# Slot tokens picked on chip, and a weight load tied to a gather, at the seam between a dense layer and routed experts

## The chip, the cores and the metric

The kernel runs on one core of one Trainium2 chip. The core has five engines that run their own instruction queues and meet through semaphores: TensorE (PE: matmuls, into PSUM), VectorE (DVE), ScalarE (ACT), GpSimd (POOL) and SyncE (SP, which here only issues DMAs). POOL also issues DMAs, the indirect ones among them: a gather reads rows whose numbers stand in a tile, a scatter writes such rows. The metric is the device time of one execution in microseconds. The kernel before took 1300.22 us, the median of three runs (1298.81 to 1301.62).

## The reference

Three stages follow each other, all in fp32. N = 4 x 576 = 2304 tokens of 512 numbers.

```python
# attention: 4 batches x 8 heads, 576 positions, head size 64
scores = q @ k.T / 8
mask = scores >= (32nd largest of each row)
x = softmax(where(mask, scores, -1e9)) @ v          # -> [2304, 512]
# dense layer, 512 -> 2048 -> 512
h = x @ w_in
x = (h * cos(h)) @ w_out
# routed experts: 8 of them, 512 -> 1024 -> 512, one per token
logits = x @ w_gate
e_idx = argmax(logits, axis=1)
gate_w = softmax(logits)[e_idx]
eom = sigmoid(x @ w_output_gate)
for e in range(8):
    mask = e_idx == e
    out[mask] = gate_w[mask] * eom[mask, e] * (relu(x[mask] @ w1[e]) @ w2[e])
```

## The kernel before

The 2304 tokens are 18 tiles of 128. Attention runs in 72 steps, and the dense layer's work on tiles 0 to 15 is woven into those steps. Tiles 16 and 17 (`LAST`) are left over and go through the dense layer alone at the end, in pieces named `late_hidden`, `late_outputs` and so on. All instructions are written out by hand, per engine, in program order; there is no scheduler. Each engine's order is the order of the code, and the waits are semaphore waits in front of single instructions.

Then come the routed experts. The tokens of each expert are dealt into *slots* of 128; there are 25 slots (`SLOTS`), and each belongs to one expert. Which token lies in which slot is only known once all tokens have been gated, so the result of the dense layer is also stored to DRAM (`y_rows`), and a table in DRAM (`slot_table`) gets, for every token, one row with its number and its weight. The expert with the most tokens among tiles 0 to 15 (`EARLY`) is the *lead* expert; slots 0 and 1 are its first 256 early tokens, so these two slots need not know the last two tiles.

One slot on PE (`slot`) is: the first product with w1 in two halves (8 matmuls of 512 columns, `first_product`), two turns of the relu'd hidden values (`turn_hidden`), the second product with w2 (8 matmuls, `second_product`), and between them the turn of the *next* slot's gathered tokens (`transpose_x`). In fp32 the trace records each of these matmuls twice, so "x8" in a row is four of them. DVE copies the turned tokens to SBUF (`copy_xT`), ACT does the relu and the scaling of the result (`scale_y`), and POOL does, per slot, a small load of the slot's ids from the table (`load_ids`), the gather of the token rows (`gather`) and the scatter of the result (`scatter`).

What the change touches lies at the seam between the two stages:

- DVE works out every early token's row in the table (`place(early)`). For slot 0 it compares each token's place with the 128 places of the slot (a one-hot of 128 x 16 x 128), multiplies it by the token numbers and reduces over the 16 tiles (L833 to L836). PE sums the result over the partitions with a matmul of one column (L1090), DVE turns that into `lead_ids` (L839), and POOL gathers slot 0's tokens by them (L450), among its 18 writes of table rows (`write_table`, L426; 9 of them ahead of the gather).
- Slot 1's tokens come the longer way: the 16 early tiles' table rows have to land in DRAM (`table_written`), then POOL loads the ids of slots 1 and 0 from the table (L459), and then gathers by them (L464). Only after that does it write the last two tiles' rows.
- PE ends the dense layer with the second half of tile 17's output, the gates of tile 16, the turn of tile 17's rows and the gates of tile 17; then it turns slot 0's tokens (L1111) and begins slot 0 (L1123). Behind the first half of slot 0's first product stand five small matmuls that count the last two tiles' tokens (`late_counts`).
- From these counts DVE gets the rows of the last two tiles (`late_rows`), and, behind the copy of slot 1's turned tokens, shares the slots out (`share_slots`); `addr_ready` then lets POOL load slot 2's ids.
- Expert weights lie in two halves of one SBUF tile, 4 MB each. SP loads the lead expert's weights when it is known, and the second expert's (`load_expert(expert_at(1), 1)`) as soon as the lead's are there and the dense layer's weights are no longer needed. The lead expert has slots 0 to 2, so the second expert's weights are wanted at slot 3.

Of the kernel before, what the change touches and what calls it, by code (L numbers as in the profile page):

```python
# [13 lines left out]
P = 128  # L14
# [120 lines left out]
def build(nc, q_tiles, q_mixed, k_T, v_blocks, w_in, w_out, w_gate, w_ogate, w1, w2, out):  # L135
# [4 lines left out]
    with ctx:  # L140
        def sb(name, shape, dt=F32, stack=ctx):
            return stack.enter_context(nc.sbuf_tensor(name, shape, dt))
# [54 lines left out]
        lead_pos = sb("lead_places", [P, EARLY])  # L197
        lead_ids = sb("lead_ids", [P, 1], I32)
# [31 lines left out]
        LTOK = sb("lead_tokens", [P, P], stack=rt)  # L230
# [29 lines left out]
        def _(sp):  # L260
# [44 lines left out]
            def expert_at(place):  # L305
                return sp.value_load(order_i[0:1, bass.ds(place, 1)], min_val=0, max_val=E - 1)
# [22 lines left out]
            sp.wait_ge(s["dense_filled"], y_fill(NT - 1))  # L329
            load_expert(expert_at(1), 1)  # L330
# [12 lines left out]
        def _(pool):  # L343
# [101 lines left out]
            for t in range(2, 9):  # L445
                write_table(t)
            pool.wait_ge(s["lead_ids_ready"], 1)
            for i in range(2):
                pool.wait_ge(y_stored[i], 16 * (EARLY // 2))
            pool.indirect_dma_start(  # L450
                out=XG[:, 0, :], out_offset=None, in_=y_dram[0:EARLY * P, :],
                in_offset=bass.IndirectOffsetOnAxis(ap=lead_ids[:, 0:1], axis=0),
                bounds_check=EARLY * P - 1, oob_is_err=False).then_inc(gathered[0], 16)
            for t in range(9, EARLY):
                write_table(t)
# [5 lines left out]
            def gather(sl, a, turn, tokens=N):  # L461
                pool.wait_ge(ids_loaded[a], turn * 16 + 16)
                wait(pool, s["xgT_filled"], sl - 3, carry)
                pool.indirect_dma_start(  # L464
                    out=XG[:, a, :], out_offset=None, in_=y_dram[0:tokens, :],
                    in_offset=bass.IndirectOffsetOnAxis(ap=TB[:, a, 0:1], axis=0),
                    bounds_check=tokens - 1, oob_is_err=False).then_inc(gathered[a], 16)
# [39 lines left out]
        def _(act):  # L507
# [184 lines left out]
        def _(dve):  # L692
# [113 lines left out]
            while sh < EARLY:  # L806
# [23 lines left out]
            link(V.scalar_tensor_tensor(out=lead_pos[:], in0=lead[:, 2:3].to_broadcast([P, EARLY]), scalar=-float(CAP), in1=col[:, 7, early],  # L830
                                        op0=ALU.mult, op1=ALU.add))
            by_place = [P, EARLY, P]
            link(V.tensor_tensor(LOH[:], lead_pos[:].unsqueeze(2).to_broadcast(by_place),  # L833
                                 place_r[:].unsqueeze(1).to_broadcast(by_place), ALU.is_equal))
            link(V.tensor_tensor(LOH[:], LOH[:], token[:].unsqueeze(2).to_broadcast(by_place), ALU.mult))
            V.tensor_reduce(LTOK[:], LOH[:].rearrange("p t r -> p r t"), AX.X, ALU.add).then_inc(s["lead_picked"], 1)  # L836
            link(V.tensor_tensor(offset[:], counted, base[:], ALU.add))
            dve.wait_ge(s["lead_summed"], 1)
            V.tensor_scalar(lead_ids[:], SPB[:, 0, 256:257], float(NOBODY), None, ALU.add).then_inc(s["lead_ids_ready"], 1)  # L839
# [69 lines left out]
        def _(pe):  # L909
# [141 lines left out]

            for st in range(LOOP):
# [36 lines left out]
            pe.wait_ge(s["lead_picked"], 1)  # L1089
            MM(SPB[:, 0, 256:257], LTOK[:], ones[:, 0:1], start=True, stop=True).then_inc(s["lead_summed"], 1)  # L1090
# [3 lines left out]
            turn_rows(17)  # L1094
            gates(17)
# [10 lines left out]

            def transpose_x(sl, a2, turn):
                pe.wait_ge(gathered[a2], turn * 16 + 16)
                wait(pe, s["xgT_copied"], sl)
                for kd in range(KD):  # L1110
                    last = TR(SPB[:, 2, kd * P:(kd + 1) * P], XG[:, a2, kd * P:(kd + 1) * P], ident[:])  # L1111
                last.then_inc(s["xgT_filled"], 1)
# [49 lines left out]
            transpose_x(0, 0, 0)  # L1162
# [59 lines left out]
```

## Time and profile before

| What | Value |
|---|---|
| median of 3 runs | 1300.22 us |
| the profiled execution's own time | 1300.39 us |
| its span, first to last instruction | 1298.3 us |
| mean granted TensorE clock | 0.98 of full |
| PE busy / DVE / ACT / POOL | 1214.8 / 854.0 / 620.1 / 558.2 us |
| chain that ended last: PE / DVE | 67% / 17% |
| PE busy between 897 and 927 us | 22.89 of 30.00 us, clock 0.83 |
| PE busy between 880 and 897 us | 16.85 of 17.00 us, clock 1.00 |

The span is from the first to the last instruction of one profiled execution, and the device time lies 2.1 us above it. A row of the timeline gives the start of an instruction (or of several alike), how long it was busy, engine, line, operation and tiles; the bracket at the end is how long the engine had been idle and what it had waited for. The ends of matmuls are modelled, so neighbours overlap by a little. The granted clock is the share of TensorE's full 2.4 GHz: 0.5 is 1.2 GHz. The landing of a DMA is counted from the start of its issue to the semaphore's rise.

### The profile page before, as it was taken

The page shows a single profiled execution, that of the slowest core. Times are in us where ns is not written, and L with a number is a line of the kernel's source. Part 1 is how long each engine was busy: PE and PEld are TensorE (multiplying, and loading weights), DVE is VectorE, ACT ScalarE, POOL GpSimd, SP SyncE. Part 2 cuts the span into 40 slices and gives each one's busy share as a digit, 9 for nine tenths or more (in the row PEclk, how much of TensorE's full clock was granted, in tenths as well). Part 3 has the DMA queues.
Part 4 walks back from the last instruction along what each step waited for, and adds up shares of the span by engine and source line. Part 5 has one row for each costly group of instructions (what it writes and reads, how often), then busy time and mean ns, then how long its engine had stood idle before and what let it go on. Part 6 is the DMA issues. An engine that isn't in the chain of part 4 may idle for free.

```text
span 1298.3 us, 17520 instructions
## 1 busy us (share of the span) xinstructions
PE 1214.8 (94%) x5748; PEld 778.2 (60%) x5749; DVE 854.0 (66%) x1716; ACT 620.1 (48%) x1032; POOL 558.2 (43%) x625
## 2 busy tenths in 40 slices
PE   2668999999999999999999999998899999999996
PEld 1446758758658568578687586684444444444443
DVE  7999998898999999989989989063311111111110
ACT  3455775875766867767758667350011111111110
POOL 2444664564655755735647646226211111111120
PEclk9987999999999999999999999998999999999998
DMA  9000011100011000010100000007241344414000
GB/s 353 17 9 17 10 49 38 29 9 17 19 38 49 19 25 2 17 46 21 57 17 9 9 9 1 17 7 218 82 164 52 144 160 162 143 34 156 21 2 0
DMA packets 31626, 73.03 MB, mean 56 GB/s; under 512 B 5658, under 2 KB 5658, under 8 KB 31040
## 3 DMA queue, kind: packets, MB, share of 16 engines
q1 hardware_dynamic: 25984, 62.43, 13.9%
q0 software_dynamic: 5568, 9.65, 2.4%
q8 instruction: 41, 0.67, 0.2%
q14 instruction: 33, 0.27, 0.1%
HBM read 64.55 MB, written 11.45 MB: 59 GB/s over the span
## 4 chain that ended last, share of the span: by engine, by line
PE 67%; DVE 17%; issue 6%; POOL 5%; ACT 3%; DMA 1%; POOLq 0%; SPq 0%; ACTq 0%
PE dense_banks L1142 13%; PE score_banks L1123 13%; PE dense_banks L986 11%; PE dense_banks L997 10%; DVE tops L707 8%; DVE scores_left L709 7%; PE score_banks L936 4%; PE small_banks L975 4%; PE score_banks L948 3%; PE score_banks L1038 1%; POOL slot_table L426 1%; PE small_banks L1022 1%; PE small_banks L970 1%; POOL h_T L409 1%; POOL probs L399 1%
## 5 line engine op out<-in xcount | busy, mean ns | idle before, releaser
L707 DVE MAX8 tops<-scores_left 128x8 f32<-128x576 f32 x432 | 304.3, 745 | 0.0
L389 POOL TENSOR_TENSOR probs<-scores,probs 128x576 f32<-128x576 f32 x144 | 216.9, 1528 | 65.4 <-ACT probs L518 64.8
L997 PE MATMUL dense_banks<-weights,h_T 128*128 128x512 f32 x512 | 234.9, 602 | 10.3 <-POOL h_T L409 10.3
L986 PE MATMUL dense_banks<-x_T,weights 128*128 128x256 f32 x1024 | 234.9, 382 | 0.0
L709 DVE MATCH_REPLACE8 scores_left<-tops,scores_left 128x576 f32<-128x576 f32 x288 | 211.4, 741 | 0.0
L986 PEld LDWEIGHTS dense_banks<-x_T,weights 128*128 128x128 f32 x1024 | 190.1, 190 | 34.8 <-issue 11.1
L1142 PE MATMUL dense_banks<-weights,expert_h_T 128*128 (+1 forms) x400 | 184.8, 595 | 0.0
L1123 PE MATMUL score_banks<-weights,x_gathered_T 128*128 (+1 forms) x400 | 182.6, 599 | 0.9 <-DVE x_gathered_T L889 0.9
L997 PEld LDWEIGHTS dense_banks<-weights,h_T 128*128 128x128 f32 x512 | 93.0, 191 | 114.4 <-issue 95.8
L707 DVE MAX8 tops<-scores 128x8 f32<-128x576 f32 x144 | 101.4, 745 | 45.9 <-ACT scores L532 45.9
L894 DVE COPY expert_h_T<-dense_banks 128x512 f32<-128x512 f32 x25 | 17.3, 691 | 171.8 <-PE dense_banks L1133 171.8
L1123 PEld LDWEIGHTS score_banks<-weights,x_gathered_T 128*128 128x128 f32 x400 | 74.8, 193 | 85.4 <-issue 85.4
L518 ACT ACTIVATE probs<-scores,top_consts 128x576 f32<-128x576 f32 x144 | 103.6, 768 | 42.7 <-POOL top_consts L382 42.7
L1142 PEld LDWEIGHTS dense_banks<-weights,expert_h_T 128*128 128x128 f32 x400 | 72.7, 192 | 72.8 <-issue 72.8
L382 POOL TENSOR_TENSOR top_consts<-tops,top_factors 128x4 f32<-128x4 f32 x72 | 27.4, 381 | 203.3 <-DVE tops L707 203.3
L526 ACT ACTIVATE probs<-probs,top_consts 128x576 f32<-128x576 f32 x144 | 110.5, 770 | 1.1 <-POOL probs L389 0.9
L399 POOL TENSOR_SCALAR probs<-probs,reciprocals 128x576 f32<-128x576 f32 x144 | 105.3, 742 | 5.5 <-DVE reciprocals L714 5.4
L532 ACT COPY scores<-score_banks 128x1152 f32<-128x1152 f32 x72 | 80.5, 1118 | 55.1 <-PE score_banks L936 45.6
L471 POOL DMA_INDIRECT out<-expert_y,slot_rows x25 | 25.7, 1030 | 186.3 <-ACT expert_y L678 186.0
L936 PE MATMUL score_banks<-k_T,q_T 64*128 64x288 f32 x512 | 91.4, 481 | 15.3 <-ACT scores L532 10.6
L709 DVE MATCH_REPLACE8 scores_left<-tops,scores 128x576 f32<-128x576 f32 x144 | 105.7, 740 | 0.0
L678 ACT ACTIVATE expert_y<-dense_banks,slot_rows 128x512 f32<-128x512 f32 x25 | 17.2, 687 | 184.1 <-PE dense_banks L1142 184.1
(181 smaller groups left out, 1471.2 us busy)
## 6 DMA issues: line engine op xcount, KB each, us to landing
weights<-in_moe_w SPq DMA_DIRECT2D x16, 2048.0 KB, 13.5
k_T<-in_k_T SPq DMA_DIRECT2D x16, 320.0 KB, 3.1
v_rows<-in_v_blocks SPq DMA_DIRECT2D x16, 320.0 KB, 3.2
y_rows<-y_rows_sb SPq DMA_DIRECT2D x18, 256.0 KB, 2.0
q_T<-in_q_tiles SPq DMA_DIRECT2D x16, 256.0 KB, 3.0
weights<-in_moe_w_in SPq DMA_DIRECT2D x1, 4096.0 KB, 16.9
weights<-in_moe_w_out SPq DMA_DIRECT2D x1, 4096.0 KB, 24.5
q_T_blocks<-in_q_mixed SPq DMA_DIRECT2D x2, 512.0 KB, 3.8
```

Source lines behind the costliest of these rows:

```text
L389: nc.gpsimd.tensor_tensor(ex, SS[:, u % 3, i, :], ex, ALU.subtract).then_inc(s["masked_done"], 1)
L399: nc.gpsimd.tensor_scalar(EX[:, u % 3, i * S:(i + 1) * S], EX[:, u % 3, i * S:(i + 1) * S], RD[:, u % 2, i:i + 1], 1.0, ALU.mult, ALU.mult ...
L518: nc.scalar.activation(EX[:, a, i * S:(i + 1) * S], SS[:, u % 3, i, :], ACT.Relu, bias=TC[:, a, i, 1:2], scale=-BIG).then_inc(s["below_don ...
L526: nc.scalar.activation(ex, ex, ACT.Exp, bias=TC[:, a, i, 0:1], scale=SCALE, accum_out=DEN[:, a, i:i + 1]).then_inc(s["exps_done"], 1)
L532: copy(SS[:, st % 3, :, :].rearrange("p i n -> p (i n)").rearrange("p (a n) -> p a n", a=4), SPB[:, :, 0:HALF]).then_inc(s["scores_copied" ...
L707: V.max(top, src).then_inc(s["tops_done"], 1)
L709: V.match_replace(WK[:, i, :], top, src, NEG).then_inc(s["tops_done"], 1)
L936: last = MM(SPB[:, 2 * h + g, 0:HALF], QT[a, qa, sp_.p, :], KT[a, sp_.p, (1 - h) * REM + g * HALF:(1 - h) * REM + (g + 1) * HALF], start=T ...
L986: last = MM(HO[:, f % 2, 0:BT], win[:, kd, f * P:(f + 1) * P], XT[:, m % 2, kd, :], start=kd == 0, stop=kd == KD - 1)
L997: last = MM(HO[:, t, :], HS[:, f, t * P:(t + 1) * P], wout[:, f, :], start=f == 0, stop=f == NF - 1)
L1123: last = MM(SPB[:, half, :], XGT[:, kd, :], weights(expert, kd * FE + half * 512), start=kd == 0, stop=kd == KD - 1)
L1142: last = MM(HO[:, 0, :], HT[:, f, :], weights(expert, KD * FE + f * DM), start=f == 0, stop=f == FEB - 1)
```

## The change

The tokens of slots 0 and 1 are now both found on chip. `lead_places`, `lead_ids` and `lead_tokens` become two columns wide; the one-hot, product and reduction run once for each slot (`pick_lead`), with the places lowered by 128 for slot 1. PE sums each (`lead_sum`), DVE turns each into ids (`lead_numbers`), and POOL gathers each (`gather_lead`): slot 0's after 5 table writes, slot 1's after 6 more. The ids of slots 0 and 1 are still read back from the table, for the scaling and the scatter, but after all 18 writes; ScalarE's `scale_y` of these slots now waits for them. PE turns slot 0's tokens ahead of the last tile's gates. SP waits for slot 2's gathered tokens before it loads the second expert's weights.

```diff
@@ SP
             sp.wait_ge(s["dense_filled"], y_fill(NT - 1))
+            sp.wait_ge(gathered[2], 16)
             load_expert(expert_at(1), 1)
@@ POOL
+            def gather_lead(sl):
+                pool.wait_ge(s["lead_ids_ready"], sl + 1)
+                pool.indirect_dma_start(
+                    out=XG[:, sl, :], out_offset=None, in_=y_dram[0:EARLY * P, :],
+                    in_offset=bass.IndirectOffsetOnAxis(ap=lead_ids[:, sl:sl + 1], axis=0),
+                    bounds_check=EARLY * P - 1, oob_is_err=False).then_inc(gathered[sl], 16)
...
-            pool.wait_ge(s["lead_ready"], 1)
-            pool.wait_ge(s["ids_cleared"], 1)
-            pool.wait_ge(s["table_written"], 16 * (EARLY + 1))
-            load_ids(1, 1, lead_addr)
-            load_ids(0, 0, lead_addr)
-            gather(1, 1, 0, EARLY * P)
             pool.wait_ge(s["rows_ready"], 2)
             for t in LAST:
                 write_table(t)
+            pool.wait_ge(s["table_written"], 16 * (NT + 1))
+            load_ids(0, 0, lead_addr)
+            load_ids(1, 1, lead_addr)
             pool.wait_ge(s["addr_ready"], 1)
-            pool.wait_ge(s["table_written"], 16 * (NT + 1))
@@ ACT, scale_y
-                if turn is not None:
+                if turn is None:
+                    act.wait_ge(ids_loaded[a], 16)
+                else:
                     act.wait_ge(out_stored[a2], turn * 16)
@@ DVE
+            link(V.tensor_scalar(lead_pos[:, 1, :], lead_pos[:, 0, :], -float(P), None, ALU.add))
+            def pick_lead(sl):
+                link(V.tensor_tensor(LOH[:], lead_pos[:, sl, :].unsqueeze(2).to_broadcast(by_place),
+                                     place_r[:].unsqueeze(1).to_broadcast(by_place), ALU.is_equal))
+                link(V.tensor_tensor(LOH[:], LOH[:], token[:].unsqueeze(2).to_broadcast(by_place), ALU.mult))
+                V.tensor_reduce(LTOK[:, sl, :], LOH[:].rearrange("p t r -> p r t"), AX.X, ALU.add).then_inc(s["lead_picked"], 1)
+                dve.wait_ge(s["lead_picked"], sl + 1)
+
+            def lead_numbers(sl):
+                dve.wait_ge(s["lead_summed"], sl + 1)
+                V.tensor_scalar(lead_ids[:, sl:sl + 1], SPB[:, 0, 256 + sl:257 + sl], float(NOBODY), None,
+                                ALU.add).then_inc(s["lead_ids_ready"], 1)
+            pick_lead(0)
             link(V.tensor_tensor(offset[:], counted, base[:], ALU.add))
+            lead_numbers(0)
+            pick_lead(1)
+            lead_numbers(1)
@@ PE
+            def lead_sum(sl):
+                pe.wait_ge(s["lead_picked"], sl + 1)
+                MM(SPB[:, 0, 256 + sl:257 + sl], LTOK[:, sl, :], ones[:, 0:1], start=True, stop=True).then_inc(s["lead_summed"], 1)
...
             turn_rows(17)
+            lead_sum(1)
+            transpose_x(0, 0, 0)
             gates(17)
...
-            transpose_x(0, 0, 0)
             slot(0, 0, 0, True, lead=True)
```

The order of PE's instructions between the dense layer and slot 0, before. The one-column sum (`lead_tokens`) stands once, and slot 0's turns (`x_gathered`) stand behind the last gates:

```order
L1048 MATMUL dense_banks<-weights,h_T 128x512 x24
L1090 MATMUL score_banks<-ones,lead_tokens 128x1
L1013 MATMUL small_banks<-ident,y_rows_sb 128x128 x4
L1048 MATMUL dense_banks<-weights,h_T 128x512 x8
L1022 MATMUL small_banks<-gate_weights,y_T 128x16 x4
L1013 MATMUL small_banks<-ident,y_rows_sb 128x128 x4
L1022 MATMUL small_banks<-gate_weights,y_T 128x16 x4
L1111 MATMUL score_banks<-ident,x_gathered 128x128 x4
L1123 MATMUL score_banks<-weights,x_gathered_T 128x512 x4
```

And now, PE at the same place, with the changed kernel's line numbers:

```order
L1065 MATMUL dense_banks<-weights,h_T 128x512 x24
L1071 MATMUL score_banks<-ones,lead_tokens 128x1
L1030 MATMUL small_banks<-ident,y_rows_sb 128x128 x4
L1065 MATMUL dense_banks<-weights,h_T 128x512 x8
L1039 MATMUL small_banks<-gate_weights,y_T 128x16 x4
L1030 MATMUL small_banks<-ident,y_rows_sb 128x128 x4
L1071 MATMUL score_banks<-ones,lead_tokens 128x1
L1077 MATMUL score_banks<-ident,x_gathered 128x128 x4
L1039 MATMUL small_banks<-gate_weights,y_T 128x16 x4
L1145 MATMUL score_banks<-weights,x_gathered_T 128x512 x4
```

A second one-column sum has come in behind the turn of tile 17's rows, and slot 0's four turns have moved from behind the last gates to ahead of them.

POOL's order from the table writes to the load of slot 2's ids, before, with each instruction's waits (the gather by `lead_ids` is slot 0's, that by `slot_rows` slot 1's; TENSOR_LOAD reads the row at which an ids' load begins):

```order
L426 DMA slot_table<-token_and_gate,token_dest 19712x2 x7
L450 DMA x_gathered<-y_rows,lead_ids 128x512 [waits y_stored1,y_stored0,lead_ids_ready]
L426 DMA slot_table<-token_and_gate,token_dest 19712x2 x7
L458 TENSOR_LOAD lead_table_rows [waits table_written,ids_cleared,lead_ready]
...
L459 DMA slot_rows<-slot_table 128x2
...
L464 DMA x_gathered<-y_rows,slot_rows 128x512 [waits ids_loaded1]
L426 DMA slot_table<-token_and_gate,token_dest 19712x2 [waits rows_ready]
L426 DMA slot_table<-token_and_gate,token_dest 19712x2
L458 TENSOR_LOAD slot_table_rows [waits y_stored0,y_stored1,table_written,addr_ready]
```

And now, POOL at the same place:

```order
L427 DMA slot_table<-token_and_gate,token_dest 19712x2 x3
L448 DMA x_gathered<-y_rows,lead_ids 128x512 [waits y_stored1,lead_ids_ready,y_stored0,ids_cleared]
L427 DMA slot_table<-token_and_gate,token_dest 19712x2 x6
L448 DMA x_gathered<-y_rows,lead_ids 128x512 [waits lead_ids_ready]
L427 DMA slot_table<-token_and_gate,token_dest 19712x2 x5
L427 DMA slot_table<-token_and_gate,token_dest 19712x2 [waits rows_ready]
L427 DMA slot_table<-token_and_gate,token_dest 19712x2
L466 TENSOR_LOAD lead_table_rows [waits table_written]
...
L467 DMA slot_rows<-slot_table 128x2
...
L466 TENSOR_LOAD slot_table_rows [waits y_stored1,y_stored0,addr_ready]
```

Slot 0's gather stands four writes earlier, slot 1's has left its place behind the table and stands among the writes, and the wait for the table comes once, ahead of the ids of slots 0 and 1.

## Rows read from the trace of the kernel before

**Rows 1.** Timeline of PE from slot 2 on: start, busy time, line, tiles

```profile
938.51 0.60 PE L1111 MATMUL score_banks<-ident,x_gathered 128*128 128x128 f32 x4
...
941.53 5.31 PE L1123 MATMUL score_banks<-weights,x_gathered_T 128*128 x12
946.68 0.60 PE L1133 MATMUL dense_banks<-ident,expert_h 128*128 128x128 f32 x4
...
956.58 5.31 PE L1123 MATMUL score_banks<-weights,x_gathered_T 128*128 x12
```

**Rows 2.** The same timeline, from the last gates to slot 1

```profile
897.52 1.07 PE L1022 MATMUL small_banks<-gate_weights,y_T 128*128 128x16 f32 x8 [0.67 <-ACT y_T L566]
900.98 1.11 PE L1111 MATMUL score_banks<-ident,x_gathered 128*128 128x128 f32 x4 [2.39 <-DMA x_gathered<-y_rows,lead_ids]
902.97 6.05 PE L1123 MATMUL score_banks<-weights,x_gathered_T 128*128 128x512 f32 x8 [0.87 <-DVE x_gathered_T L889]
908.86 0.28 PE L1101 MATMUL small_banks<-onehot,tri 128*128 128x8 f32 x2
...
922.07 1.12 PE L1111 MATMUL score_banks<-ident,x_gathered 128*128 128x128 f32 x4 [3.33 <-DMA x_gathered<-y_rows,slot_rows]
...
926.48 5.31 PE L1123 MATMUL score_banks<-weights,x_gathered_T 128*128 128x512 f32 x12
```

**Rows 3.** Windows of 1 us: busy time of each engine; granted clock behind POOL's

```profile
900.00:901.00 1.00, 0.02 (x1) 0.03 (x1) 0.00 (x0) 0.00 (x0) 0.74 (x1) 0.97 0.85 287
901.00:902.00 1.00, 1.00 (x4) 0.69 (x4) 0.00 (x0) 0.00 (x0) 0.96 (x1) 0.50 1.02 388
...
921.00:922.00 1.00, 0.00 (x0) 0.00 (x0) 0.00 (x0) 0.00 (x0) 0.80 (x1) 0.71 0.39 145
```

**Rows 4.** Timeline of DVE at the seam

```profile
877.55 2.29 DVE L833 TENSOR_TENSOR lead_place_onehot<-lead_places,slot_places 128x2048 f32<-128x2048 f32 x1
879.88 2.29 DVE L835 TENSOR_TENSOR lead_place_onehot<-lead_place_onehot,token_numbers 128x2048 f32<-128x2048 f32 x1
882.20 3.70 DVE L836 TENSOR_REDUCE lead_tokens<-lead_place_onehot 128x128 f32<-128x2048 f32 x1
...
888.26 0.16 DVE L839 TENSOR_SCALAR lead_ids<-score_banks 128x1 int32<-128x1 f32 x1 [2.28 <-PE score_banks L1090]
...
911.69 0.17 DVE L791 CAST token_dest<-col 128x2 int32<-128x2 f32 x1
...
923.22 0.69 DVE L889 COPY x_gathered_T<-score_banks 128x512 f32<-128x512 f32 x1 [6.33 <-PE score_banks L1111]
```

**Rows 5.** Timeline of POOL at the seam

```profile
877.73 3.09 POOL L426 DMA_INDIRECT slot_table<-token_and_gate,token_dest  x1 [8.54 <-DVE token_dest L791]
...
889.55 0.96 POOL L426 DMA_INDIRECT slot_table<-token_and_gate,token_dest  x1 [0.30 <-issue]
...
894.61 1.05 POOL L450 DMA_INDIRECT x_gathered<-y_rows,lead_ids  x1 [0.30 <-issue]
...
915.78 0.59 POOL L459 DMA_DIRECT2D slot_rows<-slot_table  x1 [11.25 <-issue]
...
931.64 0.57 POOL L459 DMA_DIRECT2D slot_rows<-slot_table  x1 [9.47 <-issue]
...
934.40 1.05 POOL L464 DMA_INDIRECT x_gathered<-y_rows,slot_rows  x1 [1.03 <-DMA slot_rows<-slot_table]
```

**Rows 6.** Line 464, the slots' gathers (25): from issue to landing

```profile
DMA to landing us min/median/max: 2.1/3.4/4.6
```

**Rows 7.** Line 426, the table's writes (18): from issue to landing

```profile
DMA to landing us min/median/max: 2.9/5.9/10.6
```

**Rows 8.** Timeline of SP's DMA queue: loads of the second and third expert

```profile
897.85 0.45 SPq L303 DMA_DIRECT2D weights<-in_moe_w  x1
957.64 0.38 SPq L302 DMA_DIRECT2D weights<-in_moe_w  x1
```

**Rows 9.** Line 303, second halves of the experts' weights (8): issue to landing

```profile
DMA to landing us min/median/max: 13.5/13.8/19.5
```

More of the change, by code:

```diff
@@ L196, in build @@
         place_r = sb("slot_places", [P, P])
-        lead_pos = sb("lead_places", [P, EARLY])
-        lead_ids = sb("lead_ids", [P, 1], I32)
+        lead_pos = sb("lead_places", [P, 2, EARLY])
+        lead_ids = sb("lead_ids", [P, 2], I32)
         slot_e = sb("slot_expert_id", [P, SLOTS + 2])
@@ L229, in build @@
         LOH = sb("lead_place_onehot", [P, EARLY, P], stack=rt)
-        LTOK = sb("lead_tokens", [P, P], stack=rt)
+        LTOK = sb("lead_tokens", [P, 2, P], stack=rt)
         SP = ctx.enter_context(nc.psum_tensor("score_banks", [P, 4 * 512], F32))
@@ L444, in _ @@
             late_product(LAST[1], 3)
-            for t in range(2, 9):
+            def gather_lead(sl):
[4 more added lines that the diff above has]
+                    bounds_check=EARLY * P - 1, oob_is_err=False).then_inc(gathered[sl], 16)
+            for t in range(2, 5):
                 write_table(t)
-            pool.wait_ge(s["lead_ids_ready"], 1)
+            pool.wait_ge(s["ids_cleared"], 1)
             for i in range(2):
                 pool.wait_ge(y_stored[i], 16 * (EARLY // 2))
[L450 to L454, printed above, removed]
+            gather_lead(0)
+            for t in range(5, 11):
+                write_table(t)
+            gather_lead(1)
+            for t in range(11, EARLY):
                 write_table(t)
@@ L459, in load_ids, with gather @@
                 pool.dma_start(TB[:, a, :], table[bass.ds(row, P), :]).then_inc(ids_loaded[a], 16)
-            def gather(sl, a, turn, tokens=N):
+            def gather(sl, a, turn):
                 pool.wait_ge(ids_loaded[a], turn * 16 + 16)
@@ L464, in gather @@
                 pool.indirect_dma_start(
-                    out=XG[:, a, :], out_offset=None, in_=y_dram[0:tokens, :],
+                    out=XG[:, a, :], out_offset=None, in_=y_dram,
                     in_offset=bass.IndirectOffsetOnAxis(ap=TB[:, a, 0:1], axis=0),
-                    bounds_check=tokens - 1, oob_is_err=False).then_inc(gathered[a], 16)
+                    bounds_check=N - 1, oob_is_err=False).then_inc(gathered[a], 16)
             def scatter(sl, a, a2):
@@ L829, in _ @@
             place(early)
-            link(V.scalar_tensor_tensor(out=lead_pos[:], in0=lead[:, 2:3].to_broadcast([P, EARLY]), scalar=-float(CAP), in1=col[:, 7, early],
+            link(V.scalar_tensor_tensor(out=lead_pos[:, 0, :], in0=lead[:, 2:3].to_broadcast([P, EARLY]), scalar=-float(CAP), in1=col[:, 7, early],
                                         op0=ALU.mult, op1=ALU.add))
+            link(V.tensor_scalar(lead_pos[:, 1, :], lead_pos[:, 0, :], -float(P), None, ALU.add))
             by_place = [P, EARLY, P]
[L833 to L836, printed above, removed]
+            def pick_lead(sl):
[9 more added lines that the diff above has]
+            pick_lead(0)
             link(V.tensor_tensor(offset[:], counted, base[:], ALU.add))
-            dve.wait_ge(s["lead_summed"], 1)
-            V.tensor_scalar(lead_ids[:], SPB[:, 0, 256:257], float(NOBODY), None, ALU.add).then_inc(s["lead_ids_ready"], 1)
+            lead_numbers(0)
+            pick_lead(1)
+            lead_numbers(1)
             def late_rows():
@@ L1050, in late_outputs, with transpose_x @@
                     last.then_inc(s["dense_filled"], 1)
+            def lead_sum(sl):
+                pe.wait_ge(s["lead_picked"], sl + 1)
+                MM(SPB[:, 0, 256 + sl:257 + sl], LTOK[:, sl, :], ones[:, 0:1], start=True, stop=True).then_inc(s["lead_summed"], 1)
+            def transpose_x(sl, a2, turn):
+                pe.wait_ge(gathered[a2], turn * 16 + 16)
+                wait(pe, s["xgT_copied"], sl)
+                for kd in range(KD):
+                    last = TR(SPB[:, 2, kd * P:(kd + 1) * P], XG[:, a2, kd * P:(kd + 1) * P], ident[:])
+                last.then_inc(s["xgT_filled"], 1)
             for st in range(LOOP):
@@ L1088, in _ @@
             late_outputs(17, 0)
-            pe.wait_ge(s["lead_picked"], 1)
-            MM(SPB[:, 0, 256:257], LTOK[:], ones[:, 0:1], start=True, stop=True).then_inc(s["lead_summed"], 1)
+            lead_sum(0)
             turn_rows(16)
@@ L1105, in late_counts @@
                 MM(bank[:, 2 * E:3 * E], ones[:], oh[:, 17, :], start=False, stop=True).then_inc(s["tri_done"], 1)
[L1107 to L1112, printed above, removed]
             def weights(place, at):
```

## Prediction

> **What bounds the kernel now.** I read the page first: slices, chain, groups. Attention and the dense layer fill the span up to about 840 us, and the change does not touch them. The chain that ended last runs through TensorE (PE) for most of the span; behind 927 us the expert slots repeat every 15.05 us with no wait on PE (first product of slot 2 at 941.53, of slot 3 at 956.58) [rows 1]. So whatever the change is worth lies between the last gates and slot 1, and all that comes later is carried along. I then read PE's timeline there [rows 2]. The reader should see four gaps, in the brackets at the ends of the rows. PE waits 0.67 us for ScalarE's copy before the last gates; 2.39 us for slot 0's gathered tokens; 0.87 us for VectorE's copy of the turned tokens; and 3.33 us for slot 1's tokens. Last, the granted clock [rows 3]: full until PE had been idle some 2.4 us (since 898.59, the end of the gates), half from 901 us; the second fall came inside the 3.33 us wait. So each long wait costs twice: the wait, and matmuls that then run at 1.2 instead of 2.4 GHz.
>
> **The change, term by term**, against the profiled execution's own 1300.39 us (0.17 over the median of the three runs, 1300.22).
>
> *1. Head of slot 0.* Before, PE is done with the last token tile's turning at 896.85 (the gates' start 897.52 less its 0.67 wait) and starts slot 0's product at 902.97 [rows 2]. After, the queue holds there: the second one-column sum, slot 0's four turns, the gates, the product. The sum is priced by the nearest row, a pair of 8-column matmuls, 0.28 us [rows 2]: 897.13. From the turns to the product took 1.99 us (900.98 to 902.97) with the turns at half clock; the same turns take 0.60 instead of 1.11 at full clock [rows 1], so 1.47: product at 898.6. The gates (1.07 us, lying now beside VectorE's copy) may add 0.1: 898.7. Saved: 4.3 us. The 0.67 and 0.87 waits are in this.
>
> For this the second pick on VectorE must be over when PE arrives. The first pick ran from 877.55 to 885.90 (882.20 + 3.70), 8.35 us [rows 4]. The second starts when the first numbers are written, 888.42, and ends at 896.77: just under PE's 896.85, with no cover at all. The added subtraction for the second places (0.16 us by the one-operation row at 888.26) is hidden by the 2.28 us that VectorE waits in front of that row. It also must have slot 0's tokens. GpSimd (POOL) issues that gather now in the place of the write at 889.55, four writes of 0.96 + 0.30 us earlier than 894.61 [rows 5]. Its landing took 6.4 us before (894.61 to 900.98) and takes 3.4 in the median of the slots' gathers [rows 6]: 893.0 to 895.9, ahead of 897.13 by either.
>
> *2. Half-clock product.* The first eight matmul records of slot 0 took 5.89 us (902.97 to 908.86) [rows 2]; at full clock twelve take 5.15 (941.53 to 946.68) [rows 1], eight 3.43. Without a long idle time ahead of it the clock should stay up: 2.46 us saved. The late counts that PE does next need the choice for the last two tiles, eight small operations of some 0.17 us (as the one at 911.69) [rows 4], which the 3.43 us hide.
>
> *3. Slot 1's wait.* Its gather no longer goes through the table. It is issued after six more writes, near 898.5 by the same 1.26 us each, and lands by about 905 even at 6.4 us. Slot 0's turn of those tokens would have come at 922.07 - 3.33 = 918.74 [rows 2]; it comes at 918.74 - 4.3 - 2.46 = 912.0. The 3.33 us go, with 7 us of cover.
>
> *4. The half clock behind it.* From that turn to the next slot's product took 4.41 us (922.07 to 926.48) [rows 2] against 3.02 (938.51 to 941.53) [rows 1]: 1.39 saved.
>
> Sum so far: 4.3 + 2.46 + 3.33 + 1.39 = 11.5 us; slot 1 starts at 915.0 instead of 926.48.
>
> *5. What is late next: slot 2's tokens.* The slot table cannot be made before VectorE's copy of slot 1's turned tokens, so this chain moves with the turn: turn to copy 0.64 (923.22 - 922.07, less the 0.51 of half clock), copy to gather issue 11.18 (923.22 to 934.40) [rows 4, 5], landing 3.4 (2.1 to 4.6) [rows 6]: 15.2 us, against 15.05 until PE wants them. Cost 0.2 (0 to 1.4). POOL has to be free by then. The last two tiles' rows are ready at 911.86 - 6.8 = 905.1; five early writes behind slot 1's gather keep POOL to 906.2, so its very last write starts at 907.4. A write lands 2.9 to 10.6 us after that, 5.9 in the median [rows 7]: table whole at 910.3 to 918.0. From an ids' load to the gather that waits for the ids took 2.8 us (931.64 to 934.40) [rows 5], so slot 0's ids are there at 913.1 to 920.8, and slot 2's load, due 931.64 - 923.22 = 8.42 after the copy at 912.6, is not held up before 921.0. Before, the first load stood 11.25 us [rows 5], with the table's writes landing while expert 1's weights came in (issued at 897.85 [rows 8]); these are now held back, so I take the median, ids at 916.1, and no cost. ScalarE's new wait for them stands ahead of slot 1's first relu, due at 915.0 + 3.4: the 10.6 would cost up to 2.4 us.
>
> *6. Expert 1's weights.* SyncE's new wait has the loads of all later experts queued behind it, but those wait for slots anyway. Slot 2's tokens land at 912.0 + 15.2 = 927.2; release to first issue took 1.06 us (956.58 to 957.64) [rows 1, 8], the second half goes out 0.5 later: 928.8. It lands 13.5 to 19.5 us after that, median 13.8 [rows 9]: 942.6. PE wants it at slot 3, 915.0 + 2 x 15.05 + 0.2 = 945.3. Cost nothing with 2.7 us to spare; at 19.5 it is 3.0 us of waiting and 1.4 to 2.5 of half clock. The 19.5 is the load that shared the DMA engines with the table's writes and a gather; it now shares with a gather or two and a scatter as the median ones did, so I take 13.8.
>
> Net 11.5 - 0.2 = 11.3 us: 1300.39 - 11.3 = 1289.1 on the profiled execution, 1288.9 from the median; I say 1289.0.
>
> **A rule against it.** The first table write took 3.09 us instead of 0.96, issued while VectorE ran a two-input operation (877.55 to 879.84); the next such operation, during which that write finished, took the same 2.29 us [rows 4, 5]. So here POOL waits for VectorE and not the other way. The Trainium skill (SBUF — State Buffer, Who interferes with whom) says that a VectorE instruction with two SBUF inputs and a GpSimd instruction that reads SBUF exclude each other, and that the one that starts second is blocked for the whole of the first. The trace agrees for the write and shows no case of the reverse.
>
> **Rivals.**
> - *The second pick comes late.* It runs beside POOL's writes and gather. If each of its two-input operations waits for one POOL instruction (0.96 to 1.05 us), it ends at 898.7 and PE stands 1.9 us in front of the sum, with slot 0's turns stuck behind: 1291.0, or 1293.4 if the clock falls too (2.46). For: no cover. Against: the unchanged 2.29. This is what the rule of the Trainium skill's SBUF page, named above, would do when POOL is first. Chance 0.12.
> - *The clock falls anyway*, since PE does only turns, a one-column sum and 16-column gates from the gates of tile 16 on: term 2 is lost, 1291.5. Against: before, it was still full up to 900.9 us [rows 3], after much the same small work and an idle time. Chance 0.10.
> - *Expert 1's weights are late at slot 3* by up to 3.0 us, with half clock after: 1292 to 1294.5. For: there is a load that took 19.5. Against: its company is gone. Chance 0.12.
> - *Slower: the weights' release becomes the bound.* One path, POOL's table, slot 2's ids, its gather, and then 15.3 us of weights that can't start sooner. It decides from the point where the gather lands 2.7 us later than reckoned, and eats the whole gain at 14; a table as slow as in the row of 11.25 us, with a second wait like it behind, would give about 1305. For: the load used to be issued at 897 and had 59 us to slot 3. Against: what made the table slow was that very load. Chance 0.06.
>
> **How the numbers follow.** The forecast has 0.60; its own range is 1287.3 to 1290.6 (runs of the kernel before spread by 1.4 to either side; term 5 between 0 and 1.4). The three milder rivals lie between 1291 and 1294.5 and still are faster. So the 8 in 10 range is 1287.3 to 1294.0; it leaves out the slow rival, the worst of the late weights and a little below. One measurement can tell about 0.2%, 2.6 us, from no change. Faster by more than that: the forecast, the milder rivals, less 0.06 for two of them at once with a cost I don't see: 0.88. Within: 0.06. Slower: 0.06.
>
> **What the new profile would show.** Right: no wait of PE above 0.5 us between the turn of tile 17 and slot 1's end; slot 0's first product near 898.7 and eight records in about 3.4 us; full clock from 897 to 927; slot 1's first product near 915; the load of expert 1 issued near 928 and landed before slot 3. Wrong: an idle PE in front of the second one-column sum (the pick), in front of slot 2's turns (table path), or in front of slot 3's first product (weights); a granted clock of 0.5 anywhere after 897. If slot 3 starts at 945 and the end has still not moved by 11 us, the reasoning fails in a place I have not looked at.

## The result and the profile after

The changed kernel takes 1289.70 us (median of 5 runs, 1288.21 to 1290.37) against 1300.76 for the kernel before (median of 5). The medians lie 11.1 us apart, a ratio of 0.9915; estimated from the runs the ratio is 0.9908, 95% interval 0.9896 to 0.9920. Forecast were 1289.0 and 11.3.

PE (TensorE) has no wait left at the seam. Its timeline there, in the profiled execution (1290.37 us) of the changed kernel:

```profile
897.89 0.66 PE L1030 MATMUL small_banks<-ident,y_rows_sb 128*128 128x128 f32 x4
898.41 0.38 PE L1071 MATMUL score_banks<-ones,lead_tokens 128*128 128x1 f32 x2
898.65 0.63 PE L1077 MATMUL score_banks<-ident,x_gathered 128*128 128x128 f32 x4
899.22 1.07 PE L1039 MATMUL small_banks<-gate_weights,y_T 128*128 128x16 f32 x8
900.16 3.67 PE L1145 MATMUL score_banks<-weights,x_gathered_T 128*128 128x512 f32 x8
903.67 0.28 PE L1130 MATMUL small_banks<-onehot,tri 128*128 128x8 f32 x2
...
913.39 0.60 PE L1077 MATMUL score_banks<-ident,x_gathered 128*128 128x128 f32 x4
...
916.40 5.31 PE L1145 MATMUL score_banks<-weights,x_gathered_T 128*128 128x512 f32 x12
...
928.50 0.66 PE L1077 MATMUL score_banks<-ident,x_gathered 128*128 128x128 f32 x4
...
931.57 5.31 PE L1145 MATMUL score_banks<-weights,x_gathered_T 128*128 x12
...
946.62 5.31 PE L1145 MATMUL score_banks<-weights,x_gathered_T 128*128 x12
```

No row has a bracket, where four had one in [rows 2]. To compare the two traces, count from the end of tile 17's turning: 896.85 before, 898.55 here (897.89 + 0.66).

| From the end of tile 17's turning to | before | after | saved |
|---|---|---|---|
| slot 0's first product | 6.12 | 1.61 | 4.51 |
| slot 1's first product | 29.63 | 17.85 | 11.78 |
| slot 2's first product | 44.68 | 33.02 | 11.66 |
| slot 3's first product | 59.73 | 48.07 | 11.66 |

The granted clock, in windows of the same trace (the columns as in [rows 3]), is full throughout, where it was at half twice:

```profile
900.00:901.00 1.00, 1.00 (x5) 0.62 (x5) 0.42 (x4) 0.17 (x1) 0.69 (x2) 1.00 0.00 0
...
920.00:927.00 7.00, 7.00 (x23) 3.47 (x23) 2.64 (x10) 1.19 (x2) 2.63 (x4) 1.00 0.02 2
```

The spans differ by 9.7 us only (1298.3 and 1288.6), since this execution came to the seam 1.7 us later and lost another 0.3 behind PE's last product. The 1.7 us come from far ahead of the change: they are there at 200 us already (the same turn of `probs` on PE starts at 196.21 before and at 197.92 here), and in these first 200 us the mean granted clock was 0.85 here and 0.92 in the profile of before. First the changed kernel's window, then that of the kernel before:

```profile
0.00:200.00 200.00, 146.16 (x755) 102.35 (x757) 187.79 (x393) 112.38 (x184) 98.03 (x137) 0.85 0.21 74
```

```profile
0.00:200.00 200.00, 147.17 (x760) 102.85 (x761) 188.97 (x395) 112.29 (x185) 99.49 (x138) 0.92 0.21 74
```

The second pick on VectorE (DVE), in the changed kernel's timeline:

```profile
890.03 2.28 DVE L842 TENSOR_TENSOR lead_place_onehot<-lead_places,slot_places 128x2048 f32<-128x2048 f32 x1
892.35 2.29 DVE L844 TENSOR_TENSOR lead_place_onehot<-lead_place_onehot,token_numbers 128x2048 f32<-128x2048 f32 x1
894.68 3.68 DVE L845 TENSOR_REDUCE lead_tokens<-lead_place_onehot 128x128 f32<-128x2048 f32 x1
```

It ends at 898.36, 0.2 us before PE is done with the turning. POOL's timeline shows who pays for it, and the two gathers and the ids' loads:

```profile
889.17 0.96 POOL L427 DMA_INDIRECT slot_table<-token_and_gate,token_dest  x1 [0.30 <-issue]
891.03 2.21 POOL L448 DMA_INDIRECT x_gathered<-y_rows,lead_ids  x1 [0.90 <-DVE lead_ids L850]
893.54 1.97 POOL L427 DMA_INDIRECT slot_table<-token_and_gate,token_dest  x1 [0.30 <-issue]
...
902.13 1.04 POOL L448 DMA_INDIRECT x_gathered<-y_rows,lead_ids  x1 [0.30 <-issue]
...
911.07 0.96 POOL L427 DMA_INDIRECT slot_table<-token_and_gate,token_dest  x1 [0.30 <-issue]
916.70 0.59 POOL L467 DMA_DIRECT2D slot_rows<-slot_table  x1 [4.67 <-issue]
...
925.13 1.07 POOL L472 DMA_INDIRECT x_gathered<-y_rows,slot_rows  x1 [1.07 <-DMA slot_rows<-slot_table]
```

The wait for the table fell from 11.25 us [rows 5] to 4.67. Two covers (the time by which something is ready before it is wanted) are thin. ScalarE waits for slot 0's ids and is done with them 0.55 us before slot 1's first relu, ready at 920.04 (ScalarE's timeline). And the second expert's weights (SP's timeline, then the landing of this one load of line 303) take 15.8 us from 929.81, so they are whole at 945.6. That is 1.0 us before slot 3's first product, and 0.6 before PE begins to load the weights for it (last row):

```profile
918.80 0.69 ACT L684 ACTIVATE expert_y<-dense_banks,slot_rows 128x512 f32<-128x512 f32 x1 [9.34 <-DMA slot_rows<-slot_table]
920.04 0.60 ACT L676 ACTIVATE expert_h<-score_banks 128x512 f32<-128x512 f32 x1 [0.55 <-PE score_banks L1145]
```

```profile
929.81 0.45 SPq L303 DMA_DIRECT2D weights<-in_moe_w  x1
```

```profile
DMA to landing us min/median/max: 15.8/15.8/15.8
```

```profile
946.19 0.19 PEld L1145 LDWEIGHTS score_banks<-weights,x_gathered_T 128*128 128x128 f32 x1 [0.24 <-issue]
```

### The profile page after: what moved, and what is told of

Read it like the earlier page. It is cut to its first block, busy times and chain, and to the rows that moved or that the text cites. A ratio compares the mean times of both kernels' runs of the same rounds, so it can differ in the third digit from the quotient of the medians.

```text
span 1288.6 us, 17531 instructions
## 1 busy us (share of the span) xinstructions
PE 1211.1 (94%) x5750; PEld 776.7 (60%) x5751; DVE 863.2 (67%) x1721; ACT 620.2 (48%) x1032; POOL 559.2 (43%) x625
## 4 chain that ended last, share of the span: by engine, by line
PE 71%; DVE 17%; issue 4%; ACT 3%; POOL 3%; DMA 0%; SPq 0%; ACTq 0%; POOLq 0%
PE score_banks L1145 13%; PE dense_banks L1164 13%; PE dense_banks L1003 11%; PE dense_banks L1014 10%; DVE tops L713 8%; DVE scores_left L715 7%; PE score_banks L953 4%; PE small_banks L992 4%; PE score_banks L965 3%; PE score_banks L1055 2%; PE dense_banks L1065 2%; PE small_banks L1039 1%; PE small_banks L987 1%; POOL probs L400 1%; ACT probs L522 1%
## 5 line engine op out<-in xcount | busy, mean ns | idle before, releaser
L1003 PEld LDWEIGHTS dense_banks<-x_T,weights 128*128 128x128 f32 x1024 | 190.3, 191 | 34.9 <-issue 11.1
```

The costliest lines, as they stand in the source:

```text
L1003: last = MM(HO[:, f % 2, 0:BT], win[:, kd, f * P:(f + 1) * P], XT[:, m % 2, kd, :], start=kd == 0, stop=kd == KD - 1)
```

## The experiments

All ratios are against runs of the kernel before on the same chip.

| Kernel | median us | ratio (95% interval) | waits of PE at the seam, us |
|---|---|---|---|
| changed | 1289.70 | 0.9908 (0.9896 to 0.9920) | none |
| no hold of the weights | 1292.85 | 0.9935 (0.9912 to 0.9957) | 2.9 |
| turn behind the gates | 1291.44 | 0.9928 (0.9906 to 0.9950) | 0.4, 0.9 |
| hold only, on the kernel before | 1296.11 | 0.9958 (0.9944 to 0.9972) | 0.7, 2.4, 0.9 |
| one pick | 1293.42 | 0.9940 (0.9917 to 0.9963) | 0.2, 2.8 |
| gather behind nine writes | 1298.37 | 0.9981 (0.9972 to 0.9991) | 5.9 |
| picks only | 1293.06 | 0.9936 (0.9919 to 0.9953) | 0.4, 0.9, 2.2 |
| weights released later | 1297.15 | 0.9966 (0.9955 to 0.9977) | 5.3 |
| weights released earlier | 1289.07 | 0.9913 (0.9897 to 0.9930) | none |
| pick 2.3 us longer | 1293.62 | 0.9947 (0.9930 to 0.9963) | 2.1 |
| pick 4.6 us longer | 1296.66 | 0.9967 (0.9957 to 0.9978) | 4.4 |

The intervals of no hold, turn behind the gates, one pick and picks only overlap the changed kernel's, so for these the traces carry the argument. Differences "by the medians" below are against the changed kernel's 1289.70; the kernel before took 1300.76 to 1301.42 us on the chips of the different runs, so they can be off by 0.7 us.

**No hold of the weights.**

```diff
-            sp.wait_ge(gathered[2], 16)
             load_expert(expert_at(1), 1)
```

> The changed kernel without SyncE's wait for slot 2's tokens, so the second expert's weights go out near 899 us again. My theory (the hold keeps the DMA engines clear for the table and the gathers): the table's writes land 8 to 11 us after their issue instead of about 5, the first ids' load on POOL goes out 2 to 6 us later than 916.7, ScalarE gets slot 0's ids after slot 1's first relu is due (920.0), and PE stands 1 to 6 us in slot 1, perhaps with half clock behind: 1291 to 1297 us. Rival (the hold is idle, all the gain is from the pick on chip and the moved turn): 1289.7 us as with it, no wait of PE in slots 0 to 2.

POOL's first ids' load, the one wait of PE, and a window around it (the granted clock is 1.00):

```profile
920.35 0.59 POOL L466 DMA_DIRECT2D slot_rows<-slot_table  x1 [9.07 <-issue]
```

```profile
923.83 0.66 PE L1154 MATMUL dense_banks<-ident,expert_h 128*128 128x128 f32 x4 [2.88 <-ACT expert_h L675]
```

```profile
920.00:934.00 14.00, 11.12 (x36) 5.39 (x35) 2.69 (x7) 1.79 (x4) 5.95 (x8) 1.00 0.18 51
```

It went as my theory had it: the table is waited for 9.07 us instead of 4.67, ScalarE gets the ids late, and slot 1's relu with them. Slot 1's own gather took 10.0 us instead of 5.4 and was in time. What I had left open was the clock: it stayed full here in spite of 2.9 us of waiting. The hold is worth 3.1 us by the medians.

**Turn behind the gates.**

```diff
-            transpose_x(0, 0, 0)
             gates(17)
+            transpose_x(0, 0, 0)
```

> The changed kernel with slot 0's turns behind the last gates again. My theory: the gates first wait some 0.6 us for ScalarE's copy, and the turns and VectorE's copy are bare behind them; slot 0's product starts 1.3 to 1.5 us later against the second one-column sum, and all else is the same: 1291.1 us. Rival 1 (the gates only change places with the copy): 1289.7. Rival 2 (these small waits let the clock fall before slot 0): eight records at 5.9 us instead of 3.5, 1293.5.

```profile
897.69 0.38 PE L1071 MATMUL score_banks<-ones,lead_tokens 128*128 128x1 f32 x2
898.51 1.06 PE L1039 MATMUL small_banks<-gate_weights,y_T 128*128 128x16 f32 x8 [0.44 <-ACT y_T L570]
...
900.93 3.67 PE L1145 MATMUL score_banks<-weights,x_gathered_T 128*128 128x512 f32 x8 [0.87 <-DVE x_gathered_T L906]
```

PE's timeline: two of the waits of [rows 2] are back, at full clock, and the product comes 3.24 us after the start of the second one-column sum instead of 1.75 (898.41 to 900.16 in the changed kernel): 1.49 us, inside the expected 1.3 to 1.5. The time agrees (1.7 by the medians).

**Hold only, on the kernel before.** The one line of SyncE's wait added, nothing else.

> The kernel before with nothing but SyncE's wait for slot 2's tokens. My theory: slot 0's gather lands about 5 us after its issue instead of 6.4, the table's writes about 5 instead of 7 to 10, so PE's 2.4 us wait for slot 0 becomes about 1 and the 3.3 us wait for slot 1 stays at 2 to 3.5 (slot 0 comes earlier too); the first half-clock stretch goes or is shorter: 1294 to 1298 us. Rival 1 (the hold alone makes the gain): about 1290. Rival 2 (only the pick makes it): 1300.

PE's timeline, then the landing of slot 0's gather in a window of the DMA's view (count, us):

```profile
902.08 1.09 PE L1112 MATMUL score_banks<-ident,x_gathered 128*128 128x128 f32 x4 [2.40 <-DMA x_gathered<-y_rows,lead_ids]
904.04 6.12 PE L1124 MATMUL score_banks<-weights,x_gathered_T 128*128 128x512 f32 x8 [0.87 <-DVE x_gathered_T L890]
...
919.72 0.60 PE L1112 MATMUL score_banks<-ident,x_gathered 128*128 128x128 f32 x4
...
922.73 5.31 PE L1124 MATMUL score_banks<-weights,x_gathered_T 128*128 128x512 f32 x12
```

```profile
x_gathered<-y_rows,lead_ids POOLq DMA_INDIRECT x1, 6.3
```

The time lies in the range I gave, for reasons I had the wrong way round. Slot 0's gather is not helped at all: 6.3 us with no weights in flight, 2.40 us of wait and half clock as before. Slot 1's wait, which I let stand, is gone altogether. So the hold alone gives terms 3 and 4 of the prediction: from slot 0's first product to slot 1's took 18.69 us instead of 23.51 [rows 2], 4.8 us saved where the two terms say 3.33 + 1.39. The slow landing of slot 0's gather does not come from the weights. What else is in flight there, the table's writes ahead of it or the stores of the dense layer's rows, no run takes apart.

**One pick.** The second pick, its sum and its gather taken out; after the early writes POOL loads the ids from the table and gathers slot 1's tokens by them, as before.

```diff
-            gather_lead(1)
...
+            pool.wait_ge(s["table_written"], 16 * (EARLY + 1))
+            load_ids(1, 1, lead_addr)
+            load_ids(0, 0, lead_addr)
+            gather(1, 1, 0, EARLY * P)
...
-            pick_lead(1)
-            lead_numbers(1)
...
-            lead_sum(1)
```

> The changed kernel with the second pick taken out again: slot 1's ids come through the table (16 early writes, ids' load, gather), the hold and the moved turn stay. My theory: the table's 16 early writes are whole near 912 us, slot 1's gather goes out near 916 and lands near 919.5, while PE wants it at 913.4: a wait of 5 to 7 us and 1.4 to 2.4 us of half clock: 1296 to 1299 us. Rival (with the hold the table path is quick enough): 1289.7, no wait in slot 0.

```profile
916.17 1.11 PE L1077 MATMUL score_banks<-ident,x_gathered 128*128 128x128 f32 x4 [2.84 <-DMA x_gathered<-y_rows,slot_rows]
917.07 4.01 PE L1163 MATMUL dense_banks<-weights,expert_h_T 128*128 128x512 f32 x6
```

The table path is too slow also with the hold, by 2.84 us, with half clock behind: 3.7 us by the medians. I expected 5 to 7 us of waiting: I had reckoned with the changed kernel's table, and here the sixteenth write goes out 3.5 us earlier on PE's clock. Slot 1's gather no longer stands among the writes (1.3 us), and without the second pick POOL's instructions are not slowed (2.2). Its timeline shows slot 0's gather at 1.05 us, where it took 2.21 beside the second pick:

```profile
890.82 1.05 POOL L448 DMA_INDIRECT x_gathered<-y_rows,lead_ids  x1 [0.92 <-DVE lead_ids L852]
```

**Gather behind nine writes.** Slot 0's gather put back behind nine table writes, all else as changed.

```diff
-            for t in range(2, 5):
+            for t in range(2, 9):
...
-            for t in range(5, 11):
+            for t in range(9, 11):
```

> The changed kernel with slot 0's gather behind nine table writes again (it stands behind five), all else as changed. My theory (a gather that stands behind table writes lands some 6.3 us after its issue whatever the weights do, so only its place in POOL's queue decides): counted from the first one-column sum, it goes out 8 to 9 us later on PE's clock instead of 1.5, and PE stands 5 to 6.5 us in front of slot 0's turns, with the first product at half clock: 1296.5 to 1299 us. Rival (with the weights held the gather lands in about 3.5 us and the early place is worth little): 1291.5 to 1294.

POOL's timeline, then PE's:

```profile
889.44 2.71 POOL L427 DMA_INDIRECT slot_table<-token_and_gate,token_dest  x1 [0.30 <-DVE lead_ids L850]
892.46 2.02 POOL L427 DMA_INDIRECT slot_table<-token_and_gate,token_dest  x1 [0.30 <-issue]
...
897.31 1.05 POOL L448 DMA_INDIRECT x_gathered<-y_rows,lead_ids  x1 [0.30 <-issue]
```

```profile
903.69 1.11 PE L1077 MATMUL score_banks<-ident,x_gathered 128*128 128x128 f32 x4 [5.90 <-DMA x_gathered<-y_rows,lead_ids]
...
906.16 6.46 PE L1145 MATMUL score_banks<-weights,x_gathered_T 128*128 128x512 f32 x8
```

It went as my theory had it: again 6.3 us from issue to landing, 5.9 us of waiting and half clock, 8.7 us by the medians. Of the parts that were taken out, four places in POOL's queue carry the most once the rest is in. A part of that is the second pick's doing: the gather goes out 7.3 us later on PE's clock, where four writes of 1.26 us make 5.0, since two of the writes now ahead of it are held up beside the pick (2.71 and 2.02 us instead of 0.96).

**Picks only.** The edits of the first two experiments, no hold and turn behind the gates, made together.

> The changed kernel without SyncE's wait and with slot 0's turns behind the last gates: what is left is the pick of both slots on chip and the places of the two gathers and of the ids' loads. My theory (the two parts taken out are worth what each was worth alone, about 3.1 and 1.7 us): 1294.4 us, with PE waiting some 0.4 and 0.9 us before slot 0 and some 2 us in slot 1 for the relu that stands behind the ids. Rival 1 (slot 1's tokens then come late too, since its gather took 10.0 us with the weights in flight, 1.2 us before it was wanted): 1296 or more. Rival 2 (the two overlap, since a later slot 0 leaves the ids more time): 1293.

```profile
924.40 0.66 PE L1154 MATMUL dense_banks<-ident,expert_h 128*128 128x128 f32 x4 [2.17 <-ACT expert_h L675]
```

Rival 1 is out: slot 1's tokens come in time. Between my theory and rival 2 the trace stands half way: slot 0 comes 1.5 us later and shrinks the wait for the relu by 0.7, from 2.88 to 2.17 us. The median, 1293.06, is rival 2's and close to the 1292.85 without the hold, but runs of either spread by 2 to 3 us, so it does not decide. In the profiled run, the slowest of the four at 1294.87, the clock fell soon after that wait.

**Weights released later, and earlier.** SyncE's wait for slot 3's tokens, or for slot 3's ids, in the place of slot 2's tokens.

```diff
-            sp.wait_ge(gathered[2], 16)
+            sp.wait_ge(gathered[3], 16)          # later
+            sp.wait_ge(ids_loaded[3], 16)        # earlier
```

> The changed kernel with the second expert's weights released by slot 3's tokens instead of slot 2's. Slot 3's gather lands about 6.3 us later (931.45 + 3.4 against 925.13 + 3.3). My theory (the weights' cover at slot 3 is now only 0.7 us, since they landed 16.1 us after their issue and not 13.8): the weights land near 951 to 952, PE waits 4 to 5.6 us in front of slot 3 and runs 1.4 to 2.4 us of half clock behind it: 1295 to 1297.7 us. Rival 1 (the cover is the 2.7 us of the prediction): a wait of about 3.6 and 1293 to 1295.5. Rival 2 (the release does not matter): 1289.7.

> The changed kernel with the second expert's weights released by slot 3's ids, about 3 us before slot 2's tokens land. My theory: the weights land about 3 us earlier against slot 3 (cover 3 to 4 us instead of 0.7), slot 2's gather shares the DMA engines with their first packets and lands 0 to 1.5 us later, so PE waits up to 1.5 us in front of slot 2's turns: 1289.5 to 1291 us. Rival (slot 3 was in truth waiting for the weights): 1288 to 1289.

PE's row of the later release; then SP's row, and the landing of line 303, of the earlier one:

```profile
951.38 8.03 PE L1145 MATMUL score_banks<-weights,x_gathered_T 128*128 x12 [5.26 <-DMA weights<-in_moe_w]
```

```profile
924.81 0.46 SPq L303 DMA_DIRECT2D weights<-in_moe_w  x1
```

```profile
DMA to landing us min/median/max: 14.2/14.2/14.2
```

The 16.1 us and the cover of 0.7 in these two expectations were read from the wrong load: 16.1 is the longest of the eight loads of line 303, and it belongs to the lead expert's weights, issued at 876.28. The second expert's took 15.8. The later release (issue at 935.76, 6.6 us later on PE's clock, landing after 15.2) costs 5.26 us of waiting and, with twelve records in 7.87 us instead of 5.15, half clock. Slot 3 starts 5.4 us late, so the cover was 0.6 us (6.6 less 0.6 of quicker landing, less 5.4), and the 2.7 of rival 1 is out. The earlier release has the weights whole at 939.0 (924.81 + 14.2) against slot 3 at 944.64. The wait that I expected in front of slot 2's turns did not come: slot 2's gather landed in 3.3 us, as in the changed kernel. The rival, that slot 3 had in truth waited for the weights, is out by the changed kernel's trace, which has no wait there. PE has no wait here either, and the time is the changed kernel's within what the runs can tell. Its gain is cover, 5.6 us to slot 3's product instead of 1.0, not speed.

**A longer pick.** The second pick's comparison done once or twice more, with the same numbers.

```diff
+                for _ in range(1 * sl):          # or 2 * sl
+                    link(V.tensor_tensor(LOH[:], ...same operands..., ALU.is_equal))
```

> The changed kernel with the second pick's first comparison done twice (2.3 us more on VectorE, the same numbers). My theory (the pick has no cover; the clock does not fall for so short a wait): PE stands about 2.2 us in front of the second sum, full clock after: 1291.9 us. Rival 1 (the clock falls as well): eight records of slot 0 at about 5.9 us, 1294.3. Rival 2 (PE does not wait for the pick): 1289.7.

> The same with the comparison done three times (4.6 us more on VectorE). My theory (a wait beyond the 2.4 us costs twice): PE stands about 4.5 us in front of the second sum, the clock falls to half inside it, and slot 0's eight records take about 5.9 instead of 3.5 us: 1296.6 us. Rival (the wait costs only itself): 1294.2.

PE's timeline and two windows of the first, then PE's timeline of the second:

```profile
898.63 0.38 PE L1074 MATMUL score_banks<-ones,lead_tokens 128*128 128x1 f32 x2 [2.14 <-DVE lead_tokens L848]
...
900.38 5.35 PE L1148 MATMUL score_banks<-weights,x_gathered_T 128*128 128x512 f32 x8
```

```profile
899.00:900.00 1.00, 1.00 (x12) 1.00 (x10) 0.61 (x2) 0.00 (x0) 0.69 (x2) 1.00 0.00 0
900.00:901.00 1.00, 0.93 (x4) 0.71 (x4) 0.62 (x4) 0.17 (x1) 0.80 (x1) 0.68 0.03 1
```

```profile
901.64 0.59 PE L1074 MATMUL score_banks<-ones,lead_tokens 128*128 128x1 f32 x2 [4.41 <-DVE lead_tokens L848]
...
904.54 5.42 PE L1148 MATMUL score_banks<-weights,x_gathered_T 128*128 128x512 f32 x8
```

The pick has no cover: 2.3 us more give 2.14 us of waiting, 4.6 give 4.41. On the clock the first one went to rival 1: it fell after 2.14 us of waiting too, and it fell when PE had been at work again for about 1.7 us (the sum starts at 898.63; a mean of 0.68 in the window from 900 puts the fall near 900.4). 1293.6 lies between my 1291.9 and the rival's 1294.3; 1296.66 is what was expected of the second.

## Why the prediction was right, step by step

*1, head of slot 0:* 4.51 us saved, 4.3 forecast. The second pick was over 0.2 us before PE wanted it, as reckoned. Slot 0's gather went out where I put it (891.03, or 889.33 less the 1.7 us of later arrival), but of the two landings I gave, only the long one was true: 6.3 us, whole at about 897.3, 1.3 us ahead of the turns. The median of the slots' gathers [rows 6] was not its price; the hold on its own and the late gather show 6.3 in either place, the other runs 5.6 to 6.7. Its issue, 2.21 us here and 1.05 with one pick, made no difference: it landed 6.3 us after its start in both.

*2, half-clock product:* the eight records took 3.51 us instead of 5.89, 2.38 saved, 2.46 forecast.

*3 and 4, slot 1's wait and its half clock:* from the counts to the turn 9.72 us instead of 13.21 (922.07 - 908.86), 3.49 saved; from the turn to the product 3.01 instead of 4.41, 1.40 saved; 3.33 and 1.39 forecast. Slot 1's gather landed 5.4 us after its issue at 902.13, with 5.9 us of cover where 7 were forecast. The prediction gave these two terms to the pick alone. In truth two parts can each remove them: the hold does so with the old slot 0, and the pick is needed once slot 0 comes 7 us earlier (one pick: 2.84 us of waiting).

*5, slot 2's tokens:* slot 1's product to slot 2's took 15.17 us against the 15.05 of [rows 1]: 0.1 of cost, 0.2 forecast. ScalarE's ids came 0.9 us later than reckoned (918.7 against 916.1 + 1.7) and were still in time by half a microsecond. Three differences nearly cancel in this. POOL's writes were slowed beside the pick, and the last went out at 911.07 instead of 907.4 + 1.7, 2.0 us late. It landed in 3.8 us instead of the median 5.9:

```profile
DMA to landing us min/median/max: 3.8/3.8/3.8
```

And from the whole table to slot 0's ids took 3.9 us (914.8 to 918.7), of which 1.9 passed before the ids' load went out, where I had put 2.8 for the whole. Without the hold the ids are late, and that, not the gathers, is what the hold buys in the finished kernel.

*6, the weights:* mis-sized. I took the median 13.8 us of [rows 9] because the company in flight looked like that of the median loads; it took 15.8, and 14.2 to 15.2 released early and late. Of the 2.7 us of cover to slot 3's product only 1.0 were there, and 0.6 to its first weight load. It cost nothing, so the sum held: 4.51 + 2.38 + 3.49 + 1.40 - 0.12 = 11.66 us in the two traces, 11.06 between the medians, whose runs lie 0.7 to 2.0 us to either side of them. The savings came about at the places and of the sizes that the prediction gave, the third and fourth with the hold as a second cause. That the ids and the weights were still in time, by 0.6 us each, was in part luck, since neither was priced by what it then took.

Of the rivals, none came about in the changed kernel. VectorE's operations were not held up by POOL (2.28 and 2.29 us as before); POOL's were by VectorE (2.21 and 1.97 us instead of 1.05 and 0.96). The rule of the Trainium skill (SBUF — State Buffer, Who interferes with whom), by which a VectorE operation with two SBUF inputs and a POOL instruction that reads SBUF exclude each other, has the one that starts second blocked for the whole of the first; the traces show POOL's end about 0.9 us behind VectorE's (893.24 against 892.31), which agrees with it. The reverse is still not seen: VectorE's second operation started at 892.35, while that issue of POOL's ran on for 0.9 us, and took its 2.29 us all the same. In that direction the rule did not show here.

## What to carry to other kernels

When several waits at a seam are replaced together, each part's worth depends on the others: here the hold alone gave 5 us, and taking out the early gather alone cost 9. No other part was run on its own. Read each new wait's cover from the trace after, not only its absence, since a cover of 0.2 or 0.6 us looks the same as none needed until the next edit. Read it from the very transfer that is waited for: the longest of a line's transfers can be another one. A gather's price belongs to its place in the queue: take the row of one that stands where yours will stand.

## What the runs showed of the hardware

- Slot 0's gather of 128 rows, behind a run of table writes, landed 5.6 to 6.7 us after its issue in all twelve traces (6.3 in the kernel before, the changed one, hold only, one pick and gather late). Slot 1's, behind a longer run of them, took 5.4 to 6.8, and 9.8 to 10.0 with the weights in flight (picks only, no hold). The slots' gathers, right behind an ids' load, took 3.4 in the median of the kernel before; in the changed kernel slot 3's took 6.8 beside the released weights.
- The length of a wait alone does not tell whether the clock falls. It stayed full through 2.88 us (no hold) and fell after 2.17 at the same place of the program in another run (picks only), after 2.14 (longer pick) and after 2.84 (one pick). What decides was not settled, so "each long wait costs twice" holds only for most of them.
- VectorE's reduction of 128x2048 elements with a stride took 3.70 us with a POOL product beside it and 3.68 with only POOL's DMA issues, against 2.29 for the two-input operations of the same size.
